# Seven products for eight: Strassen (Winograd's form) in the two projections out of the model width of an attention and feed-forward kernel

**Profiler page.** The page is one execution under the profiler, slowest core; times in us unless marked ns, Lnnn a source line. Parts: engine busy times, 40 slices in busy tenths (PEclk is TensorE's granted clock), DMA queues, the critical chain, the costliest instruction groups (busy, mean ns, idle before and its releaser), DMA issues.

```text
span 988.4 us, 14416 instructions
## 1 busy us (share of the span) xinstructions
PE 973.2 (98%) x5856; PEld 920.6 (93%) x5856; DVE 378.9 (38%) x590; ACT 304.6 (31%) x518; POOL 1.4 (0%) x6
## 2 busy tenths in 40 slices
...
GB/s 157 162 144 96 92 120 136 98 96 116 218 91 83 149 1 128 0 127 0 127 0 170 1 77 207 100 96 1 36 60 1 75 22 1 96 1 1 32 1 32
DMA packets 46565, 77.89 MB, mean 79 GB/s; under 512 B 23488, under 2 KB 29888, under 8 KB 44992
## 3 DMA queue, kind: packets, MB, share of 16 engines
...
...
## 4 chain that ended last, share of the span: by engine, by line
PE 71%; DVE 0%; ACT 0%; issue 0%
PE banks L761 20%; PE banks L717 20%; PE banks L777 20%; PE banks L731 10%; DVE o L893 0%; DVE p_or_g L883 0%; DVE split L885 0%; ACT split L828 0%; ACT a_or_r L826 0%
## 5 line engine op out<-in xcount | busy, mean ns | idle before, releaser
L717 PE MATMUL banks<-xy,w 128*128 (+1 forms) x1152 | 207.3, 334 | 1.7 <-PEq L89 1.7
L717 PEld LDWEIGHTS banks<-xy,w 128*128 128x128 f32 x1152 | 200.3, 188 | 2.1 <-issue 2.1
L883 DVE TENSOR_TENSOR p_or_g<-a_or_r 128x384 f32<-128x384 f32 x96 | 53.5, 558 | 204.0 <-ACT a_or_r L826 204.0
L826 ACT ACTIVATE a_or_r<-banks 128x384 f32<-128x384 f32 x96 | 47.2, 492 | 226.6 <-PE banks L761 226.5
L761 PE MATMUL banks<-xy,w 128*128 128x384 f32 x576 | 108.8, 337 | 0.0
L777 PE MATMUL banks<-w,split 128*128 128x512 f32 x432 | 107.7, 393 | 0.0
L761 PEld LDWEIGHTS banks<-xy,w 128*128 128x128 f32 x576 | 102.4, 188 | 4.3
L868 DVE TENSOR_TENSOR p_or_g<-a_or_r,banks 128x384 f32<-128x384 f32 x48 | 26.6, 554 | 192.9 <-ACT a_or_r L812 192.9
L731 PE MATMUL banks<-split,wprod_hi 128*128 128x384 f32 x384 | 97.4, 334 | 0.0
L777 PEld LDWEIGHTS banks<-w,split 128*128 128x128 f32 x432 | 80.3, 188 | 14.6
L812 ACT COPY a_or_r<-banks 128x384 f32<-128x384 f32 x48 | 23.1, 482 | 203.5 <-PE banks L717 203.5
...
## 6 DMA issues: line engine op xcount, KB each, us to landing
...
y_split<-y_new SPq DMA_DIRECT2D x6, 1536.0 KB, 5.1
xy<-y_split SPq DMA_DIRECT2D x6, 1536.0 KB, 6.7
raw<-in_w SPq DMA_DIRECT2D x16, 512.0 KB, 3.4
raw<-in_w_in_out SPq DMA_DIRECT2D x16, 512.0 KB, 3.4
...
```

What stands on the lines that cost most here:

```text
L717: last = pe.matmul(ps_ab[j % 2][:, ab, 0:TB], w12[j][:, wp, at:at + P], xy[:, bass.ds(slot + (2 * k + xp) * TB, TB)], start=(i == 0 and k ...
L826: act.activation(r[j % 2][:, :], ps_h[j % 2][:, 0:TB], ACT.Relu).then_inc(r_done, 1)
L883: dve.tensor_tensor(g[j % 2][:, :], r[j % 2][:, :], r[j % 2][:, :], ALU.mult).then_inc(g_done, 1)
```

**Old kernel.**

- median of 3 runs: 986.4 us (985.9 to 991.59)
- the profiled execution: span from first to last instruction: 988.4 us
- its own device time: not given beside the span
- TensorE busy: 973.2 us, 98%
- weight loads busy: 920.6 us, 93%
- VectorE, ScalarE, GpSimd busy: 378.9, 304.6, 1.4 us
- mean granted TensorE clock: 1.000

**Computes.**

```python
def phi(x):
    proj = np.einsum('bhsd,df->bhsf', x, w_phi)
    proj = proj - np.max(np.abs(proj), axis=-1, keepdims=True)
    return np.concatenate([np.exp(proj), np.exp(-proj)], axis=-1)
kv = np.einsum('bhsf,bhsd->bhfd', k_p, v);  z = np.sum(k_p, axis=2)
x = num / den            # then 2304 tokens of width 512
h = (x @ w1) * (x @ w2) @ w3;  y = h @ w_out          # bilinear, width 1024
out = np.maximum(y @ w_in, 0)**2 @ w_out2             # squared relu, width 2048
```

**Patch.** The 512 x 2048 weights are cut into 24 + 24 **units** instead of steps: a unit is a 2 x 2 block of weights (256 rows of the model width by 128 columns, twice each) times a 2 x 2 block of tokens (256 rows of the width by 384 tokens, twice each). There are 8 units in a block of 768 tokens (`SB`), 3 such blocks, and two halves: 48 units (`NU`). In the bilinear half the two 128-column chunks of a unit are one of w1 and one of w2; in the relu half two neighbours of w_in.

- A unit is **seven products** (order P1, P2, P6, P5, P7, P4, P3) of 2 x 3 = 6 matmuls of 384, 42 in all. Before, the same work was two steps of 24 in the bilinear half or four of 12 in the relu half: 48.
- P1, P6, P7 and P4 are added up in one PSUM bank (`y_bank`), P2, P5 and P3 in another (`z_bank`). ScalarE copies the partial sum of `y_bank` out after P1, P6 and P7 (`copy_sum`), and VectorE adds a copy to `z_bank` after P2, P5 and P3 (`add`), for the four blocks c11, c22, c12 and, left in `y_bank`, c21. Each next product into a bank waits for that reader.
- Behind each product stand 3 to 8 matmuls of the second product of an earlier unit (`fill`, `y_cuts`, `o_cuts`). `y_piece` now uses 12 matmuls of 512 tokens and 12 of 256 for each unit, where there were 24 of 384; `o_piece` has 36 of 512, as before.
- **GpSimd** makes the sums of weights for every unit (`w_sums`, four of 128 x 256) and of tokens for every block (`x_sums` and `x_last_sum`, four of 128 x 768).
- Split weights don't stay: each unit's seven combinations are split by ScalarE (`w_hi`, 1024 and 768 columns) and VectorE (`w_lo`), for every block again, and each unit's raw weights are loaded again (two DMAs). The seven token combinations of a block are split once (`x_hi`, `x_lo`, 768 columns each) into ten slots. w_out2 is loaded and split for each unit (`wo_split_hi`, `wo_split_lo`).
- x and y go to DRAM unsplit; `xt_lo_part` is gone, `xt_part` is one copy. Outputs are copied out by ScalarE (`copy_acc`).
- The first three token combinations of block 0, and the sums of unit 1, are made in the attention stage, ahead of its barrier. No loop is left in the feed-forward stage: all 48 units are written out.

```diff
-            def ab_product(t, j, n, first=False):
...
-                for ab in range(2):
-                    for i, (wp, xp) in enumerate(TERMS):
...
-                        for k in range(KD):
...
+            def product(u, i):
+                s, j = divmod(u, UNITS)
+                pe.wait_ge(ff.wc_lo, 2 * u + (1 if i < P7 else 2))
+                if j == 0:
+                    pe.wait_ge(ff.xc_lo, COMBOS * s + i + 1)
...
+                elif i == P2:
+                    pe.wait_ge(c12_done, u)
+                elif i == P6:
+                    pe.wait_ge(s1_copied, u + 1)
+                elif i == P5:
+                    pe.wait_ge(c11_done, u + 1)
+                elif i == P7:
+                    pe.wait_ge(s2_copied, u + 1)
+                elif i == P4:
+                    pe.wait_ge(s3_copied, u + 1)
+                else:
+                    pe.wait_ge(c22_done, u + 1)
+                bank = z_bank if i in (P2, P5, P3) else y_bank
+                x = x_slot(ff, s, i)
+                for t, (w, a) in enumerate(TERMS):
+                    for k in range(2):
+                        last = pe.matmul(bank, ff.wc[u % 2][:, w, i, k * P:(k + 1) * P], x[:, a, k, :],
...
+            behind = (P6, P5, P7, P4, P3, P1, P2)
+            y_cuts = (0, 3, 6, 12, 15, 18, 21, 24)
+            o_cuts = (0, 5, 10, 18, 23, 28, 32, 36)
+
+            def fill(u, i):
+                k = behind.index(i)
+                v = u - 1 if i >= P6 else u - 2
+                cuts = y_cuts if v < PHASE else o_cuts
+                second(v, cuts[k], cuts[k + 1])
+
+            for u in range(NU):
+                for i in range(COMBOS):
+                    product(u, i)
+                    fill(u, i)
+            second(NU - 2, o_cuts[5], o_cuts[7])
+            second(NU - 1, 0, o_cuts[7])
...
+            def copy_sum(u, i, out, copied, freed):
+                act.wait_ge(prod_done, COMBOS * u + i + 1)
+                act.wait_ge(freed, u)
+                act.copy(out[:, :], y_bank).then_inc(copied, 1)
...
+def w_sums(pool, ff, u):
+
+    a21, a11, a12, s2, s1, s3, a22, s4 = (ff.w_raw[w_slot(u)][:, i * W_COLS:(i + 1) * W_COLS] for i in range(8))
+    pool.wait_ge(ff.w_loaded[w_slot(u)], 32 * (u // 2 + 1))
+    pool.tensor_tensor(s1, a21, a22, ALU.add).then_inc(ff.s1_made, 1)
+    pool.wait_ge(ff.s1_made, u + 1)
+    pool.tensor_tensor(s2, s1, a11, ALU.subtract).then_inc(ff.s2_made, 1)
+    pool.tensor_tensor(s3, a11, a21, ALU.subtract)
+    pool.wait_ge(ff.s2_made, u + 1)
+    pool.tensor_tensor(s4, a12, s2, ALU.subtract).then_inc(ff.s4_made, 1)
...
+def x_last_sum(pool, ff, s):
+
+    b11, b12, b21, b22 = ff.x_blocks()
+    pool.wait_ge(ff.t2_made, s + 1)
+    pool.wait_ge(ff.xc_lo, COMBOS * s + P2 + 1)
+    pool.tensor_tensor(b21, b21, ff.x_sum[:, 1, :, :], ALU.subtract).then_inc(ff.t4_made, 1)
...
+            w_sums(pool, ff, 0)
+            x_sums(pool, ff, 0)
+            x_last_sum(pool, ff, 0)
+            w_sums(pool, ff, 1)
```

More of the change, by code:

```diff
@@ L43 @@
 TB = 384
[L44 to L45 removed]
+SB = 2 * TB
+SUPERS = TOKENS // SB
+UNITS = 8
+PHASE = SUPERS * UNITS
+NU = 2 * PHASE
 W_CHUNK = 1024
@@ new lines, in w_piece, with w_parts, w_hi @@
+def w_piece(part):
+    return (0, P7) if part == 0 else (P7, COMBOS)
+def w_parts(ff, u, part):
+    a, b = w_piece(part)
+    raw = ff.w_raw[w_slot(u)][:, (1 + a) * W_COLS:(1 + b) * W_COLS].rearrange("p (c n) -> p c n", n=W_COLS)
+    return raw, ff.wc[u % 2][:, HI, a:b, :], ff.wc[u % 2][:, LO, a:b, :]
+def w_hi(act, ff, u, part):
+    raw, hi, lo = w_parts(ff, u, part)
+    act.wait_ge((ff.s2_made, ff.s4_made)[part], u + 1)
+    if u > 1:
+        act.wait_ge(ff.prod_done, COMBOS * (u - 1))
+    act.copy(hi, raw).then_inc(ff.wc_hi, 1)
@@ L698, in _ @@
+            store_out(2 * SUPERS - 1)
+            sp.wait_ge(out_stored, 16 * 6 * SUPERS)
+        @block.gpsimd
+        def _(pool):
+            for u in range(NU):
+                s, j = divmod(u, UNITS)
+                if u + 2 < NU:
+                    w_sums(pool, ff, u + 2)
+                if s + 1 < 2 * SUPERS:
+                    if j == 1:
+                        x_sums(pool, ff, s + 1)
+                    if j == 5:
+                        x_last_sum(pool, ff, s + 1)
         @block.tensor
@@ new lines, in second @@
+            def second(u, first, last):
+                if 0 <= u:
+                    for m in range(first, last):
+                        y_piece(u, m) if u < PHASE else o_piece(u, m)
+            behind = (P6, P5, P7, P4, P3, P1, P2)
[6 more added lines that the diff above has]
+                second(v, cuts[k], cuts[k + 1])
@@ L859, in _, with part_hi @@
-            with act.Fori(1, BLOCKS) as t:
-                for j in range(KF2):
-                    g_step(j, t * KF2 + j)
+            def copy_sum(u, i, out, copied, freed):
+                act.wait_ge(prod_done, COMBOS * u + i + 1)
+                act.wait_ge(freed, u)
+                act.copy(out[:, :], y_bank).then_inc(copied, 1)
+            def part_hi(u, k, raw, f, half):
+                if u > 1:
+                    second_read(u - 2)
+                act.wait_ge(pg_raw, pieces_before(u) + k)
+                act.copy(pg[u % 2][:, HI, f, half * TB:(half + 1) * TB], raw[:, :]).then_inc(pg_hi, 1)
@@ L939, in build, with add @@
-def build(nc, qT, kT, v_full, v_tail, w_phi, w3, w_out, w12, w_in_out, ident_dram, out):
+            def add(u, out, copied, i, done):
+                dve.wait_ge(copied, u + 1)
+                dve.wait_ge(prod_done, COMBOS * u + i + 1)
+                if u > 0:
+                    if i == P5 and u <= PHASE:
+                        dve.wait_ge(pg_raw, pieces_before(u))
+                    else:
+                        k = {P2: 1, P5: 2, P3: 2 if u <= PHASE else 4}[i]
+                        dve.wait_ge(pg_lo, pieces_before(u - 1) + k)
+                dve.tensor_tensor(out[:, :], {P2: s1, P5: s3, P3: s2}[i][:, :], z_bank, ALU.add).then_inc(done, 1)
```

696 lines of the change are left out of this document (375 added, 321 removed).

**After the run.** The kernel now needs 3.2% less time.

| | before | after |
|---|---|---|
| median (runs) | 986.17 us (985.9, 986.4, 991.59, 985.94) | 956.27 us (953.42, 959.12, 959.34, 953.41) |
| ratio | | 0.9682, interval 0.9641 to 0.9723 |
| span of the profiled execution | 988.4 us | 951.6 us (its own time 953.42) |

Faster by 3.2% by the ratio. The forecast was 945.0 us in 938 to 962, so the sign and the range held, and the median is 11.3 us above the forecast.

A forecast was written before the change was run, and what follows sets the result against it. TensorE, busy 98% of the span, was taken as the bound. 988.4 - 49.9 + 1.6 + 0.8 + 2.1 + 2.1 + 1.5 = 946.6 us of span, so a median of about 945, range 938 to 962.

The forecast's parts named there:

- Fewer matmuls, -49.9: Feed-forward stage: 42 matmuls of 384 a unit instead of 48, 288 fewer at 0.1733 us each, -49.9 us.
- y_piece, +1.6, and units of 11.5 and 15.7: Second products at 512 and 256 columns add 1.6 us; bilinear units take 11.5 us, relu units 15.7.
- the first price: Cost of one matmul of 384 columns, read from repeated steps of the old bilinear half: 0.1733 us.
- P4's wait for s3, 0: Bilinear units: P4's weight load has 0.1 us left after the s3 copy, taken as 0; 2 to 7 us if missed.
- Rival B: Every bilinear unit misses the s3 wait by 0.2 to 0.3 us, a weight load shows: +6, 951 us; 13%.
- Block changes, +0.8: Second unit of blocks 4 and 5: ScalarE's output-bank copy and weight split make the s2 copy 0.4 us late; +0.8 us.
- The seam, +2.1: Between attention and feed-forward: GpSimd's sums, 1.6 us per token sum and 0.6 per weight sum, hold the barrier; +2.1 us.
- GpSimd beside VectorE, +1.5: Delays from GpSimd sums and VectorE splits running together: +1.5 us, with ends 0 and +12.
- rival A: GpSimd and VectorE hold each other up, 0.5 us in each of 24 units: +12 us, 956 us; 12%.
- Unit 0, +2.1: First feed-forward unit has no fill matmuls, so its products wait for splits and copies, ending at 9.4 us; +2.1 us.
- rival C: Idle at the seam, then a thin unit 0, leaves TensorE at 1.2 GHz for a unit: +5 to +8, 951 us; 10%.
- Minus 2.0 for the median: Whole kernel: the runs' median was put 2.0 us below the profiled span, taking 946.6 to about 945 us.

The follow-up runs named there:

- e2: Changed kernel with product P3 multiplied twice in each unit, bringing back six matmuls a unit: 1000.34 us, ratio 1.0134.
- e5: Changed kernel with the bilinear half's second products in four groups of six instead of seven groups of three or six: 952.28 us (one run).
- e4: Changed kernel with three 256-column matmuls instead of six between P7 and P4 in the bilinear half, the others behind P4: 964.49 us (one run).
- e3: Changed kernel with GpSimd's sums cut to 8 columns each, so the numbers computed differ: 949.32 us, ratio 0.9577.
- e7: Changed kernel with the last token sum in its own tile and a block's three other token sums spread over three units: 949.57 us, ratio 0.9597.
- e10: e9 with unit 0 reordered: ScalarE splits unit 1's first weights before copying s2, VectorE adds c22 before unit 1's second weight split: 945.09 us, ratio 0.9542.
- e0: The changed kernel run again, unedited: 956.61 us, ratio 0.9665; its profiled execution was of the upper group of run times.
- e1: Changed kernel with the four GpSimd weight sums of unit 1 moved from ahead of the barrier to behind it: 953.25 us, ratio 0.9637.
- e9: e7 with ScalarE's part of unit 0's weight split moved inside attention's head pair 3, ahead of the kv copy: 949.59 us, ratio 0.9590.

**Why the prediction was right, and where it was short.**

- **Fewer matmuls, -49.9.** Right. e2 gives 46.8 back and covers 3 of waits.
- **y_piece, +1.6, and units of 11.5 and 15.7.** The lengths were right (0.36 and 0.70 us for three). The units are 11.65 and 15.73. The step that failed is the first price: 0.1733 us holds in an unbroken run of 384s, and a product of six between others costs 1.06 to 1.07 instead of 1.04. 24 x 0.15 = +3.6 us, the largest single miss; e5 supports the reading. That the relu units came out at 15.73 for 15.7 is in part luck: the price of a 512, (4.19 - 2.08) / 9, took up the longer distances of the twelve 384s beside it.
- **P4's wait for s3, 0.** Right, with 0.2 us to spare for the 0.1 of the forecast, as e4 shows. Rival B didn't come.
- **Block changes, +0.8.** The step named ScalarE's copy of the last output banks in the second unit of blocks 4 and 5. What came was 3.5 us (0.6, 0.6 and 2.0 in units 9, 17 and 33, and small ones), from another cause: VectorE slowed by three token sums in a row. e3 removes all of it, e7 the three large ones.
- **The seam, +2.1.** The place and the chain were right, the sums mis-sized: 0.72 for 0.6 and 2.38 for 1.6, five in 5.22 us for 4.0, and the seam +3.35. Three passes of the memset, the upper end, make 2.3 + 4 x 0.76 = 5.3 us and +3.4 (the forecast wrote +3.2), so the bound held and the choice of two passes failed. The ratio of the Trainium skill ("GPSIMD Engine Reference", Performance versus the Vector engine) had given an estimated 5.2 and +3.3, and the trace agrees to the tenth in the sum. By parts it agrees less, so that is luck in part: 1.96 times VectorE's 0.96 is 1.9 for the token sum, which took 2.38 beside a VectorE split (1.81 in attention), and four small sums took 2.9 for the other 3.3.
- **GpSimd beside VectorE, +1.5.** The step failed by where it looked. It asked whether both fit in a unit, and they do; the cost came where three 768-column sums meet VectorE's fullest unit. All sums together cost 5.2 us of stage (e3), so rival A had the mechanism, not the place or the +12. The 1.5 was a guess between its ends.
- **Unit 0, +2.1.** It took 11.39 us where 9.4 was laid out. Waits of 0.66 and 1.54 us came for P4 and P3. P4's was foreseen, but not as a copy held up by the weight split of unit 1 (e10); P3's is contention, as e3 has 0.09. On top came rival C. The stretches of the seam, columns as in the earlier trace rows:

```profile
282.00:285.00 3.00, 1.57 (x5) 1.60 (x6) 0.88 (x2) 1.56 (x2) 0.94 (x2) 0.64 0.29 73
285.00:288.00 3.00, 3.00 (x16) 2.95 (x15) 1.80 (x4) 1.95 (x3) 0.93 (x2) 0.79 0.28 102
288.00:291.00 3.00, 2.34 (x14) 2.05 (x14) 3.00 (x3) 2.57 (x4) 3.00 (x3) 1.00 0.00 0
```

  The granted clock is 0.64, 0.79, then 1.00: 3.4 us at 1.2 GHz, and 6.8 in e0, where it is low until 293.8. C's condition came (idle, then a thin unit), but not its price of +5 to +8: the low clock lasted for a third of the unit that C assumed. It fell with seams of 2.6 and 2.2 us too (e1, e7, e3), while before's seam of 2.1, with an unbroken run of matmuls behind it, kept it. What it cost is seen against e0. The changed kernel, then e0:

```profile
283.43 6.74 PE L846 MATMUL banks<-xc,wc 128*128 128x384 f32 x30 [5.03 <-PEq L220]
...
293.68 2.52 PE L846 MATMUL banks<-xc,wc 128*128 128x384 f32 x13 [1.54 <-DVE c L1036]
```

```profile
288.77 7.76 PE L846 MATMUL banks<-xc,wc 128*128 128x384 f32 x30 [5.02 <-PEq L220]
...
299.13 2.15 PE L846 MATMUL banks<-xc,wc 128*128 128x384 f32 x11 [0.64 <-DVE c L1036]
```

  With twice the time at 1.2 GHz the first thirty matmuls take 1.0 us longer and the wait for c is 0.9 shorter: unit 0 takes 11.48 us for 11.39. So VectorE's late add set its length there, and what the longer low clock cost stood under that wait. The granted clock of 1.0 behind the seam, which the prediction named as a sign, didn't come.
- **Attention, nothing.** Missed altogether: the weight split of unit 0 moved into attention costs 1.43 us of TensorE's idle time and 1.7 us of start, as e9 shows. The prediction has no term for that move, put it at nothing without a reason, and never laid it beside the next head pair.
- **Minus 2.0 for the median.** Wrong. The span of an execution is 1.8 us (changed kernel) or 2.0 us (before) below its own time, not above it; the 2.0 came from setting a profile of the upper group against a median of the lower. After's median lies between its groups, and 953.4 is the figure for the lower one.

The stage once more: 24 x (11.65 + 15.73) = 657.1 us steady, where 24 x (11.5 + 15.7) = 652.8 was forecast, +4.3; 3.5 at block changes and 0.5 in unit 2 for 0.8, +3.2; and 3.6 in units 0 and 1, where 2.1 was put for unit 0 and 1.5 for delays by GpSimd anywhere, so that this sum agrees by luck. The rest of the difference is rounding in the forecast's terms. With the seam (+1.25) and attention (+1.7) every large miss has the same sign, and the range held because its upper end took in two rivals together.
